# Experts of 160-row tiles: a 32-row second part in quarters, plain fp32 in four column groups

## The diff under test

A tile takes 160 rows: 128 and a second part of 32. The second part's rows are held in quarters: 32 rows times four quarters of a row on 128 partitions, gathered and stored 512 bytes at a time by numbers computed on GpSimd. Its products are plain fp32, 32 columns of the array for each of four quarters of the output. They read the loaded weights themselves (for tile 0 the hi and the lo copy), so all 16 chunks of an expert have a buffer of their own, which is held until the second part has read it. The up products of the second part are issued in the tile ahead, before its last six down products; its transposes and down products come beside the tile's own up products. A filler tensor (`to_64_of_128`) keeps the large tensors at their addresses. Below is the core of the diff; the edits of GpSimd's waits, of ScalarE's and VectorE's copies and of the last tokens' lists that follow from it are left out.

```diff
-ERAW = 2 * RAW
...
-ET, EH = 192, 2
-REST = ET - P
+REST, JG = 32, 4
+ET, EH = P + REST, 2
+QF, QD = EF // JG, DM // JG
 EFO = EF // CH
 FPO = CH // P
 EUPCH = KD * EF // CH
 ECH = 2 * EUPCH
+ERAW = ECH
 MAXT = (N + P + (E - 1) * (ET - 1)) // ET + 1
 MAXT += MAXT % 2
 T1 = MAXT - E + 2
 assert (T1 - 1) * ET >= N + P - ET
+SLOTS_IN = 32
 ROWS = E * N
 TROWS = ROWS + P
...
-        rows = [sb(f"rows{i}", [P, EH, DM], to=moe) for i in range(2)]
-        pxT = [ps(f"pxT{i}", [P, KD, P], to=moe) for i in range(EH)]
+        relu_rest = sb("relu_rest", [P, QF], to=moe)
+        hT_rest = sb("hT_rest", [P, QF // P, P], to=moe)
+        xe_of.append(make_xe(1))
+        xe_hi, xe_lo, xe_rest = ([xe_of[i][n] for i in range(2)] for n in range(3))
+        rows = [sb(f"rows{i}", [P, DM], to=moe) for i in range(2)]
+        rows_rest = [sb(f"rows_rest{i}", [P, QD], to=moe) for i in range(2)]
+        pxT = ps("pxT", [P, KD, P], to=moe)
+        rest_bank = ps("rest_bank", [P, 512], to=moe)
         pe_h = [ps(f"pe_h{i}", [P, CH], to=moe) for i in range(EFO)]
         phT = [ps(f"phT{i}", [P, FPO, P], to=moe) for i in range(EFO)]
-        py = [ps(f"py{i}", [P, DM], to=moe) for i in range(EH)]
+        py = ps("py", [P, DM], to=moe)
+        rest_out = ps("rest_out", [P, 512], to=moe)
+        pxT_rest, phT_rest = rest_bank[:, 0:P], rest_bank[:, P:P + QF].rearrange("p (c t) -> p c t", t=P)
+        py_rest, pe_rest = rest_out[:, 0:QD], rest_out[:, QD:QD + QF]
...
                     sp.wait_ge(w_lo_done, NCH + t * ECH + ch + 1 - ERAW)
-                    sp.dma_start(raw(ch % ERAW), we[bass.ds(e, 1), ch, :, :].rearrange("a p s -> p (a s)")).then_inc(w_raw_in[ch % ERAW], 16)
+                    if not isinstance(t, int) or t > 1:
+                        sp.wait_ge(rest_up_done if ch < EUPCH else rest_down_done, t)
+                    sp.dma_start(raw(ch), we[bass.ds(e, 1), ch, :, :].rearrange("a p s -> p (a s)")).then_inc(w_raw_in[ch], 16)
...
+            def rest_at(dst, slots, done):
+                nc.gpsimd.tensor_scalar(dst[:, :], slots[:, 1, 0:1], float(JG), group_f[:, :], ALU.mult, ALU.add).then_inc(done, 1)
...
+            def scatter_rest(t, p, uses):
+                pool.wait_ge(scatter_slots_in[p], (uses + 1) * SLOTS_IN)
+                if not isinstance(t, int):
+                    take_waits(t * 3)
+                rest_at(scatter_at[p], scatter_slots_of[p], scatter_at_done)
+                pool.wait_ge(scatter_at_done, t + 1)
+                pool.wait_ge(rest_rows_done, t + 1)
+                if not isinstance(t, int):
+                    take_waits(t * 3 + 1)
+                pool.indirect_dma_start(out_quarters, bass.IndirectOffsetOnAxis(scatter_at[p][:, :], 0), rows_rest[p][:, :], None,
+                                        bounds_check=last_quarter, oob_is_err=False).then_inc(rows_stored[p], 16)
+
...
+            def rest_weights(t, p, ch):
+
+                if is_first(t):
+                    return [w[:, e_chunk(p, ch)].bitcast(F32) for w in (w_hi, w_lo)]
+                return [raw(ch)]
+
+            def rest_up(t, p):
+
+                if not is_first(t):
+                    pe.wait_ge(w_hi_done, NCH + t * ECH + EUPCH)
+                pe.wait_ge(xe_rest_done, t + 1)
+                wait(pe, rest_rows_done, t)
+                for k in range(KD):
+                    terms = [rest_weights(t, p, k * EFO + o) for o in range(EFO)]
+                    for n in range(len(terms[0])):
+                        for j in range(JG):
+                            o, at = divmod(j * QF, CH)
+                            last = nc.tensor.matmul(pe_rest[j * REST:(j + 1) * REST, :], xe_rest[p][:, k * REST:(k + 1) * REST],
+                                                    terms[o][n][:, at:at + QF], start=(k == 0 and n == 0),
+                                                    stop=(k == KD - 1 and n == len(terms[0]) - 1))
+                last.then_inc(rest_up_done, 1)
+
+            def transpose_h_rest(t):
+                pe.wait_ge(relu_rest_done, t + 1)
+                for c in range(QF // P):
+                    last = nc.tensor.transpose(phT_rest[:, c, :], relu_rest[:, c * P:(c + 1) * P], ident[:, :])
+                last.then_inc(rest_transposed, 1)
+
+            def rest_down(t, p):
+                if not is_first(t):
+                    pe.wait_ge(w_hi_done, NCH + t * ECH + ECH)
+                pe.wait_ge(hT_rest_done, t + 1)
+                for f in range(EFB):
+                    terms = rest_weights(t, p, EUPCH + f)
+                    at, c = divmod(f, QF // P)
+                    for n, w in enumerate(terms):
+                        for j in range(JG):
+                            last = nc.tensor.matmul(py_rest[j * REST:(j + 1) * REST, :], hT_rest[:, c, at * REST:(at + 1) * REST],
+                                                    w[:, j * QD:(j + 1) * QD], start=(f == 0 and n == 0),
+                                                    stop=(f == EFB - 1 and n == len(terms) - 1))
+                last.then_inc(rest_down_done, 1)
...
+            def over_tile(t, p):
+                transpose_h_rest(t)
+                e_up(t, p, 0)
+                rest_down(t, p)
+                e_up(t, p, 1, range(KD // 2))
+
+            def main_tile(t, p):
+                pe.wait_ge(xe_rest_done, t + 1)
+                idle(rest_bank[:, P:]).then_inc(rest_transposed, 1)
+                e_up(t, p, 0)
+                pe.wait_ge(relu_rest_done, t + 1)
+                idle(rest_out).then_inc(rest_down_done, 1)
+                e_up(t, p, 1, range(KD // 2))
+
+            def begin_rest(t, p):
 
                 over = over_of(t)
                 with pe.If(over > 0):
+                    rest_up(t, p)
...
+            def first_rest(p):
                 pe.wait_ge(over_done, 1)
                 over = over_of(0)
+                pe.wait_ge(gathered[1 - p], 16 * EH)
+                pe.wait_ge(xe_lo_done, 1)
                 with pe.If(over > 0):
-                    e_up(0, p, 1, 0)
-                    e_up(0, p, 1, 1, range(KD // 2))
-                    transpose_h(0, 1, 0)
-                    e_up(0, p, 1, 1, range(KD // 2, KD))
+                    rest_up(0, p)
+                    transpose_main(1 - p)
+                    transpose_h_rest(0)
+                    rest_down(0, p)
+                    transpose_rest(1 - p)
...
             def routed_tile(s, p, t, more=True):
                 if is_first(t):
-                    first_second_half(p)
+                    first_rest(p)
+                    begin_rest(t + 1, 1 - p)
                     return
-                e_up(t, p, 0, 0)
-                e_up(t, p, 0, 1)
-                transpose_h(t, 0, 0)
-                second_half(t, s, p, more)
+                over = over_of(t)
+                with pe.If(over > 0):
+                    over_tile(t, p)
+                with pe.Else():
+                    main_tile(t, p)
+                transpose_h(t, 0)
+                e_up(t, p, 1, range(KD // 2, KD))
+                e_down(t, p, s + p, 0, range(FPO // 2))
+                transpose_h(t, 1)
+                e_down(t, p, s + p, 0, range(FPO // 2, FPO))
+                if more:
+                    transpose_xe(t + 1, 1 - p, s + p)
+                e_down(t, p, s + p, 1, range(FPO // 2))
+                if more:
+                    begin_rest(t + 1, 1 - p)
+                e_down(t, p, s + p, 1, range(FPO // 2, FPO))
```

More of the change, by code:

```diff
@@ L70 @@
 assert KD * GW == P and E + 1 <= GW
+assert JG * REST == P and QD == P and JG == KD
 assert NB == FB and DM == CH and NB % SLOTS == 0
@@ L688, in constants @@
                 if s == 6:
[L689 to L692, removed]
+                    for j in range(JG):
+                        link(nc.gpsimd.memset(group_f[j * REST:(j + 1) * REST, :], float(j)))
                     link(nc.gpsimd.memset(tick[:, 0:3], 0.0))
@@ L740, in row_of @@
                 return pool.value_load(meta[0:1, bass.ds(t + (T1 - E), 1)], min_val=0, max_val=TROWS - 2 * P)
+            last_quarter = pool.to_reg(N * JG - 1)
+            x2_quarters = x2_dram.rearrange("n (j d) -> (n j) d", j=JG)
+            out_quarters = out.rearrange("n (j d) -> (n j) d", j=JG)
             def load_slots(dst, row, landed):
[L743 to L748, removed]
+                pool.dma_start(dst[:, 0, :], slot_table[bass.ds(row, P), :]).then_inc(landed, 16)
+                pool.dma_start(dst[:, 1, :], slot_table[bass.ds(row + P, REST), :].unsqueeze(0).broadcast_to([JG, REST, 2])).then_inc(landed, 16)
@@ L749, in gather @@
+            def gather(t, p, uses):
                 wait(pool, rows_done[p], uses)
-                wait(pool, gather_slots_in[p], uses * 16)
+                wait(pool, gather_slots_in[p], uses * SLOTS_IN)
                 if not isinstance(t, int):
[L752 to L756, removed]
@@ L771, in _ @@
[L771 to L778 removed]
+                    take_gather_waits(2 * t - (E + 3))
```

(64 more changed lines are left out.)

386 lines of the change are left out of this document (164 added, 222 removed).

## The program it belongs to

```python
def _moe2_ref(x, w_skip, w_gate, w1, w2):        # x: 2304 x 512, w1: 8 x 512 x 1024
    do_compute = x @ w_skip > 0
    out = x.copy()
    xc = x[do_compute]
    logits = xc @ w_gate
    e_idx = np.argmax(logits, axis=1)
    probs = np.exp(logits - logits.max(-1, keepdims=True))
    probs /= probs.sum(-1, keepdims=True) + 1e-09
    gate_w = probs[np.arange(len(xc)), e_idx]
    y = np.zeros_like(xc)
    for e in range(E):
        mask = e_idx == e
        if mask.any():
            y[mask] = gate_w[mask, None] * (np.maximum(xc[mask] @ w1[e], 0.0) @ w2[e])
    out[do_compute] = xc + y
    return out
```

## The kernel as it stood

| | before |
|---|---|
| device time, median of 3 | 688.52 us (688.07 to 688.97) |
| the profiled execution: time, span | 686.59 us, 685.0 us |
| TensorE busy | 664.5 us (97%) |
| VectorE busy | 379.1 us (55%) |
| ScalarE busy | 355.7 us (52%) |
| GpSimd busy | 147.0 us (21%) |
| share of TensorE in the chain that ended last | 90% |
| mean granted TensorE clock | 0.994 |

### One profiled run, no edit

One profiled execution on the slowest core, in us unless ns is written; L12 is line 12 of the kernel. 1 busy time (PEld: TensorE's weight loads), 2 busy tenths in 40 slices (PEclk: granted clock), 3 DMA queues, 4 the chain that ended last, 5 costly groups with the idle time before them and its releaser, 6 DMA issues.

```text
span 685.0 us, 13197 instructions
## 1 busy us (share of the span) xinstructions
PE 664.5 (97%) x4577; PEld 563.4 (82%) x4578; DVE 379.1 (55%) x1358; ACT 355.7 (52%) x1025; POOL 147.0 (21%) x176
## 2 busy tenths in 40 slices
PE   8999999999999999999999999999999999999993
PEld 4578888888888889989889899898887888887872
DVE  3867865555455534334344243344657797677951
ACT  4877866655655533333333333333446685656740
POOL 3456511231223102001001010010022542223411
PEclk9999999999999999999999999999999999999997
DMA  6557734324421250200201102001244887686920
GB/s 211 188 156 251 255 118 165 96 75 114 146 76 41 80 171 1 93 1 4 90 1 34 58 0 92 0 0 68 87 108 146 255 295 239 194 266 196 299 72 14
DMA packets 45154, 81.52 MB, mean 119 GB/s; under 512 B 6595, under 2 KB 10691, under 8 KB 45089
## 3 DMA queue, kind: packets, MB, share of 16 engines
q1 hardware_dynamic: 41360, 75.01, 34.2%
q0 software_dynamic: 3184, 4.64, 2.2%
q10 hardware_dynamic: 544, 1.05, 0.4%
HBM read 65.06 MB, written 17.47 MB: 120 GB/s over the span
## 4 chain that ended last, share of the span: by engine, by line
PE 90%; DVE 3%; POOL 2%; issue 2%; ACT 2%; DVEq 0%; POOLq 0%
PE ph L1451 28%; PE px L1464 28%; PE py L1589 7%; PE pe_h L1552 6%; PE pscore L1401 3%; PE py L1593 3%; PE pe_h L1556 3%; PE ptrans L1410 3%; PE pctx L1423 2%; PE px L1659 1%; PE phT L1572 1%; POOL probs L706 1%; PE ph L1475 1%; PE pxT L1529 1%; PE ph L1481 1%
## 5 line engine op out<-in xcount | busy, mean ns | idle before, releaser
L1451 PE MATMUL ph<-x_hi,w_hi 128*128 128x256 f32 x576 | 166.0, 288 | 0.4 <-DVE x_lo L1092 0.4
L1189 DVE SCALAR_TENSOR_TENSOR gated<-gated,ph 128x256 f32<-128x256 f32 x144 | 60.6, 421 | 185.7 <-ACT gated L920 185.7
L1451 PE MATMUL ph<-x_lo,w_hi 128*128 128x256 f32 x576 | 160.4, 279 | 0.0
L1451 PE MATMUL ph<-x_hi,w_lo 128*128 128x256 f32 x576 | 160.3, 278 | 0.0
L1464 PE MATMUL px<-w_hi,g_hi 128*128 128x512 f32 x288 | 117.7, 409 | 0.0
L1451 PEld LDWEIGHTS ph<-x_hi,w_hi 128*128 128x128 f32 x576 | 108.2, 188 | 7.6 <-issue 3.3
L1464 PE MATMUL px<-w_hi,g_lo 128*128 128x512 f32 x288 | 113.6, 394 | 0.0
L1464 PE MATMUL px<-w_lo,g_hi 128*128 128x512 f32 x288 | 113.0, 392 | 0.0
L1451 PEld LDWEIGHTS ph<-x_lo,w_hi 128*128 128x128 f32 x576 | 108.7, 189 | 3.6
L1451 PEld LDWEIGHTS ph<-x_hi,w_lo 128*128 128x128 f32 x576 | 108.6, 188 | 0.0
L920 ACT ACTIVATE gated<-ph 128x256 f32<-128x256 f32 x144 | 54.9, 382 | 100.0 <-PE ph L1451 100.0
(11 more groups left out here) (218 smaller groups left out, 1038.7 us busy)
## 6 DMA issues: line engine op xcount, KB each, us to landing
w_raw<-we SPq DMA_DIRECT2D x64, 256.0 KB, 3.6
more_raw<-we SPq DMA_DIRECT2D x64, 256.0 KB, 4.3
w_raw<-wf SPq DMA_DIRECT2D x32, 256.0 KB, 3.7
vs<-vw SPq DMA_DIRECT2D x16, 384.0 KB, 3.1
qs<-qT SPq DMA_DIRECT2D x16, 288.0 KB, 3.9
ks<-kT SPq DMA_DIRECT2D x16, 288.0 KB, 4.7
xT_dram<-x_stage SPq DMA_DIRECT2D x16, 288.0 KB, 3.0
x_lo<-xT_dram SPq DMA_DIRECT2D x8, 512.0 KB, 4.1
```

The costliest lines, as they stand in the source:

```text
L1189: nc.vector.scalar_tensor_tensor(gated[s % 2][:, :], gated[s % 2][:, :], 1.0, ph[s % 2][:, 0:TT], ALU.add, ALU.mult).then_inc(gated_done, 1)
L1451: last = nc.tensor.matmul(ph[f % 2][:, 0:TT], up_w(w, k, f), x[p][:, k, :], start=(at == 0 and n == 0), stop=(at == KD - 1 and n == 2))
```

## On the chip

The kernel now needs 1.1% less time.

The changed kernel takes 681.51 us (median of 4, 677.89 to 685.23) against 688.3 us (687.18 to 688.97) before: ratio 0.9894, 95% interval 0.9869 to 0.9919, so 6.8 us are gained where 18.8 were forecast, and the time lies outside the range of 661 to 679. In the profiled execution, which took 685.2 us, the span is 683.6 us (685.0 before) and TensorE is busy for 649.9 us instead of 664.5. So 14.6 us of TensorE's work are gone and 1.4 us of the span.

A forecast was written before the change was run, and what follows sets the result against it. TensorE's chain was taken to bound the expert stage. Savings of 16.5 us in tiles 2, 3, 4 and 6, 1 in tile 7 and 1 for a store fewer made 18.5 to 19 us: 669.5 us, range 661 to 679.

The forecast's parts named there:

- The saving in tiles 2, 3, 4 and 6: Expert tiles with rows beyond 128: cheaper second-part products on TensorE save 4.1 us a tile, 16.5 us in all.
- Tile 0: nothing saved: First expert tile: its second part takes hi and lo weights, twice the products, so it gains nothing.
- The tiles without rows beyond 128: Tiles 1, 5, 7: other products cover some 2 us of waits; 1 and 5 gain nothing, 7 about 1 us.
- The floor of 15 us a tile: Expert tiles: weights take 13.2 us of all queues' time, gathers and stores 1.7 us more; no tile below 15 us.
- The way to the other side: Tiles take 160 rows, not 192: two experts with more add two 15 us tiles, about 699 us; slower: chance 0.08.

The follow-up runs named there:

- Mending the branches: Changed kernel with only small branches left in each tile and the sides of the last tile's branch over further tiles exchanged on all engines: 675.03 us, ratio 0.9811.
- best kernel: Changed kernel with both branch edits, the passage from tile 0 to 1 reordered, and VectorE doing tile 0's second rows directly behind its first: 668.63 us, ratio 0.9714.
- short branches: Changed kernel with up products moved outside the tile's branch; two small branches choose transposes or down products, or a placeholder: 677.43 us, ratio 0.9854.
- exchanged sides: Changed kernel with the long branch's two sides swapped, so tiles without rows beyond 128 fall through: 679.11 us, ratio 0.9859.

## Looking back

### Why the prediction was wrong

**The main cause.** The forecast was 669.5 us, the kernel took 681.5. The work that the change takes off TensorE is worth about what was forecast; two new kinds of waiting, which the forecast left out, take two thirds of it back. One is the passage from the first to the second of the eight expert tiles (numbers 0 and 1), which costs 7.8 us in one profile of the changed kernel and 6.3 in another (tile 1 began 9.1 us later than before in the first, but 1.3 of these were there ahead of the passage). The other is the jump over unused code ahead of tiles without rows beyond 128 (numbers 1, 5 and 7): 3.9 us ahead of tile 5 and 3.3 ahead of tile 7 in one profile, with TensorE at its lower clock behind them. Mending the branches alone brought the time from 681.5 to 675.0 us (ratio to before 0.9772 to 0.9849, where the changed kernel has 0.9869 to 0.9919), and the order of steps in the passage from there to 668.6 us (0.9698 to 0.9729): 12.9 us with all products as in the change, where 12.0 were missing.

That 668.6 us lies so near 669.5 is in part luck. From tile 1's start to tile 7's this best kernel needs 102.7 us instead of 119.1, 16.4 us less where 16.5 were forecast; but four tiles save 4.8 us each, 19.2 us, and some 3 us of it go to the lower clock in tile 1 and to waits in tile 5, which the forecast did not have.

**The saving in tiles 2, 3, 4 and 6 (right, a little small).** The forecast took off 9.3 us of products, put 5.3 us in their place and counted 4.1 us a tile, 16.5 in all (9.3 less 5.3 is 4.0, and four times that 16.0). Measured, a tile went from 22.1 to 17.3 us, 4.8 us: the new products took 4.0 us, so 8.8 went. Plain fp32 in four column groups cost 1.86 us for the up product, 1.88 us for the down product (3 us were assumed) and 0.22 us for two transposes. That the four groups overlap was read off the gate's products, and held.

**"Tile 0: nothing saved" (the step that failed).** The forecast said that the first tile takes hi and lo weights, twice the products, and so saves nothing; it priced the products only. The up product did take 3.6 us at the full clock (5.3 us in the first profile, where its first half ran at the lower clock) and the down product 3.7. But the step passed over what the change put between them, all to be read in its code: a wait for tile 1's rows ahead of tile 0's second part (1.3 us), a wait for two banks to be cleared (1.1 us), one for ScalarE's copy of the hidden rows (0.8 us), and a placeholder of tile 1 that waits for tile 0's second rows on VectorE, which stood behind three weight chunks and the first rows there (3.7 us); in between TensorE idled enough that tile 1's first products ran at the lower clock, 0.63 us each instead of 0.40. Put in another order, with the branches mended, the passage gave back 4.0 us (675.0 to 671.0 us), and tile 0's rows done one behind the other another 2.4 (668.6 us); only the two together, 6.4 us, are clear of noise. Tile 1 then began at 540.4 us, as before the change (540.2): ordered so, tile 0 costs what the forecast said. Letting the loads of expert 2 go early instead, alone, gave 686.0 us, with tile 1 beginning at 551.5 us: the late loads do not hold the passage.

**The tiles without rows beyond 128 (the second step that failed).** The forecast said that other products now cover their waits and that only the 15 us of the queues bound them. It did not ask what covers the branch. Before, the jump over the unused side fell where TensorE waited for the hidden rows anyhow, or behind 3.9 us of queued products: 0.42 us were left, and with that branch exchanged alone the kernel before did not change (ratio 0.999, 0.9978 to 1.0003). Now only six products, 1.5 us, are queued behind the last short branch, and the long side holds the tile's own up products too. In four profiles with the long branch the gap ahead of tile 5 was 3.9, 1.0, 3.4 us and nothing; with short branches or exchanged sides it was nothing in all of seven. Where there was a gap, the placeholder ran 1.40 us after a 16 KB packet of an instruction queue had landed, all three times, and the gap was the longer, the later that packet began. (In the profile without a gap a packet landed only after the placeholder had run.) Ahead of tile 7 it was 2.5 to 6.3 us in all six profiles with the flag and the last branch as they were, and nothing in all five with the last branch exchanged. (The kernel that always runs the second part has no flag to branch on and still 1.4 us ahead of tile 7.) Short branches brought the median to 677.4 us, the last branch with them to 675.0. The Trainium skill, Runtime: NRT & Kernel Launch, Instruction fetch mechanics, says that a taken branch whose target lies outside the pages at hand must wait until its page is fetched. The trace agrees for tile 5, by the packets just named. For tile 7 it is not shown: in the repeated run of the changed kernel the one packet of that queue in the 3.98 us gap began only 0.28 us before the gap ended and took 1.86 us, so it did not end it. That the gap is the jump past the loop is shown by the last branch's exchange, which was made on all engines at once; what its length consists of no run here shows.

**The lower clock.** The forecast priced none. Behind the gaps ahead of tiles 5 and 7 of the changed kernel (3.86, 3.32 and, repeated, 3.98 us) twelve products took 4.1 to 4.4 us instead of 2.8; behind the gap of 0.98 us in the repeated run they took 2.88. Whether this also makes the spread is not shown: ten runs of the changed kernel lie between 677.9 us (mean granted clock 0.989) and 685.2 us (0.982), and five of the best kernel between 667.8 and 669.3; but the kernel with both branches mended and no gap ahead of tiles 5 and 7 in its profile still spread from 673.6 to 678.2 us.

**The floor of 15 us a tile (held; that it binds is not tested).** In the best kernel none of tiles 1 to 6 is under 15.4 us. What is left in it are 1.6 us of waiting for a relu that ScalarE does behind chunks of which one had waited 2.8 us for its load, and 2.3 us ahead of down products, of which the 1.7 us in tile 5 end with VectorE's lo half of the hidden rows, behind weight chunks. No run takes the loads away. Moving ScalarE's relu ahead of the chunks without moving VectorE's chunks to match cost 25 us (693.7 us), since VectorE then waited 42.1 us for chunks that ScalarE had not split.

**The way to the other side (did not come).** No expert has over 160 rows; eight tiles ran.

### What to carry to other kernels

Price the code around a branch, not only its sides: count which products are already queued when the sequencer jumps, keep the likely side falling through, and keep each side small. Where work is moved into the tile ahead, walk through the first and the last tile engine by engine, since a placeholder that waits for an engine in program order stops as long as real work would. And move a producer's steps only together with its consumer's: 25 us were lost by reordering one of two coupled engines.

### What the runs showed of the hardware

- Plain fp32 products of 32 columns in four column groups overlap: a round of four with 256 columns goes by in 0.46 us (1.86 us for four rounds), though each of its eight records, two for a product, is 0.38 us long; a round with 128 columns takes 0.23 us (1.88 us for eight).
- The gap of a far jump varies from run to run of the same kernel, 3.86 us in one profile and 0.98 us in another, at the same place in the program. In both the first product behind the jump ran 1.40 us after the end of a 16 KB packet of an instruction queue, and that packet, itself 1.2 us long, began 2.9 us later in the one profile than in the other, measured from the products queued ahead of the jump.
- Standing still had a price of its own: behind the gap of 2.48 us that short branches left ahead of tile 7, twelve products took 4.42 us at a granted clock of 0.65 (652 to 656 us) where they take 2.80 at 1.00.
